# The last product of attention over all 128 rows, with zero rows beside the packed values of a pair of heads

### What is the reference?

```python
def sm_attn(qq, kk, vv):
    s = scale * np.matmul(qq, kk.transpose(0, 1, 3, 2))
    s = s - np.max(s, axis=-1, keepdims=True)
    a = np.exp(s)
    a = a / (np.sum(a, axis=-1, keepdims=True) + 1e-09)
    return np.matmul(a, vv)
# q, k, v: (8, 8, 576, 64) batch, heads, tokens, head size; p: (8, 8, 32, 64); float32
p_packed = sm_attn(p, k, v)                # 32 packed rows for each head
out = sm_attn(q, p_packed, p_packed)       # its last product is where the change acts
x = out.transpose(0, 2, 1, 3).reshape(B * S, H * D)      # 4608 tokens x 512

# feed-forward 1: w_gate, w_val 512 x 1536, w_out 1536 x 512
xn = x / np.sqrt(np.mean(x * x, axis=-1, keepdims=True) + 1e-06) * rms_g
g = xn @ w_gate
x = (g * (1.0 / (1.0 + np.exp(-g))) * (xn @ w_val)) @ w_out
# feed-forward 2: w_in 512 x 2048, w_out 2048 x 512
h = x @ w_in
out = (h * np.cos(h)) @ w_out
```

### What does the change do?

The tiles of the rounded packed values and their rests get one block for each pair of heads instead of one for two pairs. In each block the 64 rows of the pair hold the values and the other 64 rows are zero, set once on GpSimd at the start. The last product then takes all 128 rows of both operands. The rounding on ScalarE and the subtraction on VectorE are two instructions each, one for each half of the rows. The counts that the engines wait for at the start go from 8 to 10.

```diff
--- before.py
+++ after.py
@@ -132,8 +132,8 @@
         ppt = packed("ppt", att, [PAIRS, 2 * NP])
         e2 = packed("e2", att, [CH, H * NP])
         pp = packed("pp", att, [GROUPS, P])
-        pphi = packed("pphi", att, [GROUPS, P], F32R)
-        pplo = packed("pplo", att, [GROUPS, P], F32R)
+        pphi = packed("pphi", att, [PAIRS, P], F32R)
+        pplo = packed("pplo", att, [PAIRS, P], F32R)
         a2hi = packed("a2hi", att, [GROUPS, S], F32R)
         a2lo = packed("a2lo", att, [GROUPS, S], F32R)
         xt = packed("xt", att, [KC, S])
@@ -369,7 +369,8 @@
         def _(pool):
             for tensor, value in (
                     (ident[:], 0.0), (pp[:], 0.0),
-                    (ones[:], 1.0), (a1[:, :, S:CH * P], 0.0), (e2[:, CH - 1, :], 0.0), (eps_col[:], RMS_EPS)):
+                    (ones[:], 1.0), (a1[:, :, S:CH * P], 0.0), (e2[:, CH - 1, :], 0.0), (eps_col[:], RMS_EPS),
+                    (pphi[:].bitcast(F32), 0.0), (pplo[:].bitcast(F32), 0.0)):
                 nc.gpsimd.memset(tensor, value).then_inc(consts, 1)
             pool.wait_ge(consts, 1)
             nc.gpsimd.affine_select(out=ident[:], in_=ident[:], compare_op=ALU.not_equal, fill=1.0, base=0,
@@ -531,12 +532,12 @@
                     pe.wait_ge(pp_lo, b + 1)
                     wait_read(pe, b, A2_USE + 1)
                     wait_read(pe, b, A2_USE + 2)
-                g, rows = c // 2, slice(c % 2 * 2 * NP, (c % 2 + 1) * 2 * NP)
+                g = c // 2
                 for half in range(2):
                     cols = slice(half * HALF, (half + 1) * HALF)
                     bank = enter_ring(b, X_USE + 2 * c + half)
-                    product(bank[:, 0:HALF], pphi[rows, g, :], pplo[rows, g, :], a2hi[rows, g, cols],
-                            a2lo[rows, g, cols], True, True).then_inc(ring_filled, 1)
+                    product(bank[:, 0:HALF], pphi[:, c, :], pplo[:, c, :], a2hi[:, g, cols],
+                            a2lo[:, g, cols], True, True).then_inc(ring_filled, 1)
 
             def sum_squares(b, r):
 
@@ -643,7 +644,7 @@
                     if f >= LAG1:
                         output(u + TILES, FH + f - LAG1)
 
-            pe.wait_ge(consts, 8)
+            pe.wait_ge(consts, 10)
             keep_warm(8)
             phase1(pe, part)
             pe.wait_ge(w_split, W2_FIRST)
@@ -719,7 +720,10 @@
 
             def round_packed(b):
                 wait_read(act, b, PACK_USE)
-                nc.scalar.activation(pphi[:], pp[:], ACT.Copy).then_inc(pp_hi, 1)
+                for i in range(2):
+                    rows = slice(i * 2 * NP, (i + 1) * 2 * NP)
+                    last = nc.scalar.activation(pphi[rows, i:PAIRS:2, :], pp[rows, :, :], ACT.Copy)
+                last.then_inc(pp_hi, 1)
 
             def keep_turned_packed(b):
                 bank = from_ring(b, PP_USE)
@@ -921,7 +925,7 @@
 
             act.wait_ge(consts, 3)
             nc.scalar.activation(half_pi[:], ones[:, 0:1], ACT.Copy, scale=HALF_PI).then_inc(consts, 1)
-            act.wait_ge(consts, 8)
+            act.wait_ge(consts, 10)
             phase1(act, part)
             tiles(act, half2)
             tiles(act, layer2)
@@ -984,7 +988,11 @@
 
             def rest_of_packed(b):
                 dve.wait_ge(pp_hi, b + 1)
-                nc.vector.tensor_tensor(pplo[:], pp[:], pphi[:].bitcast(F32), ALU.subtract).then_inc(pp_lo, 1)
+                for i in range(2):
+                    rows = slice(i * 2 * NP, (i + 1) * 2 * NP)
+                    last = nc.vector.tensor_tensor(pplo[rows, i:PAIRS:2, :], pp[rows, :, :],
+                                                   pphi[rows, i:PAIRS:2, :].bitcast(F32), ALU.subtract)
+                last.then_inc(pp_lo, 1)
 
             def rest_of_probs2(b, k):
                 dve.wait_ge(a2_hi, b * 3 + k + 1)
@@ -1197,7 +1205,7 @@
                         for c in range(KC):
                             rest_of_x(t + 2 * TILES + 1, c)
 
-            dve.wait_ge(consts, 8)
+            dve.wait_ge(consts, 10)
             dve.wait_ge(g_loaded, 16)
             phase1(dve, part)
             tiles(dve, half2)
```

### What does the profiler show before the change?

One profiled execution on the slowest core, in us unless ns is written; L12 is line 12 of the kernel. 1 busy time (PEld: TensorE's weight loads), 2 busy tenths in 40 slices (PEclk: granted clock), 3 DMA queues, 4 the chain that ended last, 5 costly groups with the idle time before them and its releaser, 6 DMA issues.

```text
span 1856.4 us, 25532 instructions
## 1 busy us (share of the span) xinstructions
PE 1831.5 (99%) x9306; PEld 1494.8 (81%) x9306; DVE 1012.2 (55%) x1556; ACT 668.5 (36%) x1081; POOL 482.0 (26%) x399
## 2 busy tenths in 40 slices
PE   8799999999999999999999999999999999999999
PEld 6677777777888888888888878888888888888887
DVE  3754564555454233322222376767767676767675
ACT  2345545544432221211111134343434343434343
POOL 3501111101344343311111632222222222222222
PEclk9999999999999999999999999999999999999999
DMA  6533324330322322211111310010101010101000
GB/s 222 167 128 148 147 73 150 121 122 23 127 98 79 125 97 96 85 68 62 46 50 59 122 57 23 24 46 0 45 0 45 0 45 0 45 0 45 0 23 23
DMA packets 40869, 131.81 MB, mean 71 GB/s; under 512 B 3696, under 2 KB 4720, under 8 KB 32880
## 3 DMA queue, kind: packets, MB, share of 16 engines
q1 hardware_dynamic: 40816, 131.09, 19.5%
HBM read 83.89 MB, written 47.19 MB: 71 GB/s over the span
## 4 chain that ended last, share of the span: by engine, by line
PE 96%; DVE 3%; ACT 1%; issue 0%; POOL 0%; DVEq 0%; ACTq 0%
PE ps L442 31%; PE ps L444 30%; PE ps L443 30%; PE ps L503 1%; PE ps L460 1%; PE ps L636 1%; PE ps L489 1%; PE ps L475 0%; PE ps L545 0%; PE ps L522 0%; ACT xt L745 0%; DVE xraw L1036 0%; DVE xlo L1041 0%; DVE tmp L1016 0%; DVE angle L1175 0%
## 5 line engine op out<-in xcount | busy, mean ns | idle before, releaser
L424 POOL TENSOR_TENSOR glo<-gate,ghi 128x512 fp32r<-128x512 f32 x144 | 191.7, 1331 | 588.5 <-ACT ghi L914 588.5
L395 POOL TENSOR_TENSOR hlo<-prod,hhi 128x512 fp32r<-128x512 f32 x108 | 147.0, 1361 | 700.7 <-ACT hhi L774 700.7
L1046 DVE TENSOR_TENSOR sig<-sig,ps 128x512 f32<-128x512 f32 x108 | 74.2, 687 | 370.9 <-ACT sig L769 370.9
L914 ACT ACTIVATE ghi<-gate 128x512 fp32r<-128x512 f32 x144 | 91.1, 632 | 405.2 <-DVE gate L1184 405.2
L442 PE MATMUL ps<-wout,ghi 128*128 128x512 f32 x576 | 224.8, 390 | 2.6 <-POOL glo L424 2.6
L442 PE MATMUL ps<-xhi,win 128*128 128x512 f32 x576 | 225.2, 391 | 0.0
L444 PE MATMUL ps<-xhi,win 128*128 128x512 f32 x576 | 224.4, 390 | 0.0
L443 PE MATMUL ps<-xlo,win 128*128 128x512 f32 x576 | 224.4, 390 | 0.0
L443 PE MATMUL ps<-wout,ghi 128*128 128x512 f32 x576 | 224.4, 390 | 0.0
L444 PE MATMUL ps<-wout,glo 128*128 128x512 f32 x576 | 224.4, 390 | 0.0
L1167 DVE TENSOR_SCALAR turns<-ps 128x512 f32<-128x512 f32 x144 | 99.4, 690 | 169.5 <-PE ps L444 168.4
(11 more groups left out here) (111 smaller groups left out, 3173.8 us busy)
## 6 DMA issues: line engine op xcount, KB each, us to landing
xraw<-x_scratch SPq DMA_DIRECT2D x17, 1024.0 KB, 5.3
k_sb<-k_t SPq DMA_DIRECT2D x16, 576.0 KB, 5.2
q_sb<-q_t SPq DMA_DIRECT2D x8, 1152.0 KB, 5.1
x_scratch<-xt SPq DMA_DIRECT2D x8, 1152.0 KB, 4.3
xn_scratch<-xraw SPq DMA_DIRECT2D x9, 1024.0 KB, 3.8
part_scratch<-tmp SPq DMA_DIRECT2D x9, 1024.0 KB, 5.1
xraw<-xn_scratch SPq DMA_DIRECT2D x9, 1024.0 KB, 6.8
tmp<-part_scratch SPq DMA_DIRECT2D x9, 1024.0 KB, 4.8
```

The source lines that it names most:

```text
L395: nc.gpsimd.tensor_tensor(hlo[f % RING1][:], prod[f % 2][:], hhi[f % RING1][:].bitcast(F32), ALU.subtract).then_inc(h_lo, 1)
L424: nc.gpsimd.tensor_tensor(glo[f % RING2][:], gate2[f % 2][:], ghi[f % RING2][:].bitcast(F32), ALU.subtract).then_inc(g_lo, 1)
L914: nc.scalar.activation(ghi[e % RING2][:], gate2[e % 2][:], ACT.Copy).then_inc(g_hi, 1)
L1046: nc.vector.tensor_tensor(sig[f % 2][:], sig[f % 2][:], ps[:, GATE_BANK, :], ALU.mult).then_inc(gv_free, 1)
```

### How long did it take before?

| | before |
|---|---|
| time, median of 3 | 1854.01 us (1852.22 to 1857.13) |
| span of the profiled execution | 1856.4 us (its own time is in the same range) |
| TensorE busy | 1831.5 us, 99% |
| VectorE busy | 1012.2 us, 55% |
| ScalarE busy | 668.5 us, 36% |
| GpSimd busy | 482.0 us, 26% |
| TensorE's share of the chain of waits | 96% |
| mean granted clock of TensorE | 0.994 |

### What happened to the run time?

Change in run time: -0.36%.

| | before | after |
|---|---|---|
| time, median of 5 | 1854.32 us (1852.22 to 1857.13) | 1848.40 us (1847.56 to 1848.71) |
| ratio after to before | | 0.9964 (95% interval 0.9953 to 0.9975) |
| span of the profiled execution | 1856.4 us | 1845.7 us |
| TensorE busy | 1831.5 us | 1821.0 us |
| mean granted clock | 0.994 | 0.996 |

What follows compares the result with a forecast made beforehand. The prediction took TensorE to bound the kernel and summed -8.2 us from the bursts, +1.1 from the later start and +0.8 from the rounding to -6.3 us. It forecast 1848 us, range 1844 to 1854 us.

Steps and rivals of the forecast that it cites:

- What bounds the kernel: Where the change acts, TensorE is busy 99% of the span, so time given back there shortens the end one for one.
- The size: Steady bursts of batches 2 to 7: 0.4 us lost at the two ends of each goes, 18 x 0.4 = 7.2 us.
- The wait for the copy out of the ring inside the long burst stays: Inside the longer attention burst, the waits for copies out of the ring were to remain; no gain counted.
- About 1 us from batches 0 and 1: Bursts of the first two batches were to give about 1 us more beyond the 7.2 us.
- The later start: Start-up: two more memsets of 512 elements delay the count TensorE waits for ahead of its first products, about 1.1 us.
- The second rounding instruction: Start-up: rounding in two instructions of about 0.42 us, ahead of the token scores' copy, costs 0.4 us per batch 0 and 1.
- In later batches ScalarE has room for it: After batches 0 and 1, ScalarE was to have room for the doubled rounding; no cost counted.
- The other side: Later start-up and changed TensorE load bring one more lower-clock stretch, some 8 us more, 1856 us; no separate chance given.
- the case that the loss at the ends of a burst belongs to any change of operands: At burst ends, the loss comes from any operand change, not the tile: 1855 us; no separate chance given.

### Why was the prediction right?

The main cause is the change of TensorE's array tile. The last product of attention runs as bursts: 6 or 12 small matmuls back to back between feed-forward products. Each switch between the 128-row and the 64-row tile costs about 0.2 us in the stream of matmuls, and before the change every burst made two of them. Taking all 128 rows removes them. This was shown by parts: with the product over 128 rows alone, without the zero rows and none of the side work, the kernel took 1846.57 us against 1855.62 before; with the side work alone, and the product back on 64 rows, 1856.87 us; with the whole change, 1848.70 us beside them. (The side work is the zero rows, set by two memsets on GpSimd, and the rounding and the subtraction in two instructions each.) That it is the switching and not the 64 rows was shown by putting only one of three matmuls back on 64 rows: the kernel took 1869.75 us, and a burst with four switches 2.02 us, against 1.65 with two and 1.25 with none.

Point by point:

- **What bounds the kernel: TensorE, so that its time is given back one for one.** Right. Six batches became 1.17 us shorter each, 7.0 us, and the rest of the kernel from the first burst of batch 2 on takes 1709 us in the three profiled executions with all products on 128 rows and 1716 us in both with all on 64. The 1.2 us that the three bursts of a batch give up are found whole in the batch.
- **The size: 0.4 us for each of 18 bursts, 7.2 us.** Right: 1.65 to 1.25 us for a short burst. The columns stay at 288 and the interval at 0.13 us, whether 64 or 128 rows are read. The Trainium skill ("TensorEngine Tiling (Array Packing)", Key Properties) says that changing the tiling mode drains TensorE; the traces here agree in so far as each change costs 0.2 us, while a drain as such shows in no row.
- **The wait for the copy out of the ring inside the long burst stays.** Right: the second pair of the burst still starts 0.39 us after the start of the last matmul of the first (460.04 to 460.43 us after, 470.04 to 470.43 us before).
- **About 1 us from batches 0 and 1.** It counted the tile alone, and of that only about 0.4 us is found in batch 1 (0.09 us ahead of its first burst, 0.15 behind it, 0.13 around the second); in batch 0 it does not stand out. But behind the first burst of batch 1 the two profiled kernels with all 64-row products also ran feed-forward products at the lower granted clock, which cost 1.6 us, and the three profiled executions with all products on 128 rows did not. With it the sum is 6.9 + 1.6 + 0.4 = 8.9 us, close to the 9.05 us that the 128 rows alone gained. That these 1.6 us belong to the tile is likely and not shown. For it speaks the mean granted clock of all executions: 0.9951 in the 24 with the product on 64 rows, 0.9968 in the 9 on 128 rows beside them. Two of the 24 had 0.998 all the same; they took 1852.31 and 1853.98 us, still more than the 1848.88 us of the slowest execution of the whole change beside them, which had 0.998 too.
- **The later start: 1.1 us.** Two more memsets delay the constants that TensorE waits for. The mechanism is right, the size was 0.8: TensorE's first products moved from 2.29 to 3.08 us. A memset of 512 elements took 0.52 us, not twice the 0.32 of one of 256, and they follow each other at 0.46 us, so the identity matrix was ready 0.93 us later; and before, TensorE had waited 0.14 us longer for another constant from ScalarE.
- **The second rounding instruction: 0.4 us for each of batches 0 and 1.** Wrong on the path, right on the engine. ScalarE took 0.84 us instead of 0.42, but TensorE runs ten filler matmuls (`keep_warm`) meanwhile. In batch 0 they end at about 22.75 us before and 22.84 after, and the token scores began at 22.68 us before and 22.77 after. In batch 1 the scores began 2.84 us after the rounding did both with one instruction (the 128 rows alone) and with two (the first profile of the whole change), since the filler matmuls took 2.34 us in both. The delay lies in slack that the filler already covers.
- **In later batches ScalarE has room for it.** Wrong for batch 2, right from batch 3 on. In batch 2 the second instruction reaches TensorE through ScalarE's next work and VectorE's: two pieces of the token scores start 0.27 and 0.28 us later, 0.55 us in all. From the first burst of batch 2 on, the kernel with the side work alone takes 1715.9 us against 1716.0 before.
- **The other side: one more stretch at the lower clock, 1856 us.** It did not come; in batch 1 the clock went the other way. The prediction also gave 1855 us for the case that the loss at the ends of a burst belongs to any change of operands. The burst of 1.25 us after excludes it: there the operands still change at both ends.

The total, 1848.4 us against the 1848 foretold, is closer than its terms, and that is in part luck: 1.6 us of gain from the clock was not foreseen, the tile in batches 0 and 1 gave some 0.6 us less than foretold, and the side work was traced at 1.35 us instead of 1.9. The parts found add up to a gain of about 7.5 us (8.9 less 1.35); measured were 5.9 us, and 6.9 us when the whole change ran again beside the partial kernels. By the medians the side work cost 2.1 us against the 128 rows alone, and 1.25 us (interval -0.4 to 3.3) against the kernel before, where 1.9 were foretold. Of it 1.35 us are traced to a cause: 0.8 us for the later start and 0.55 us in batch 2. The remainder may lie in where stretches of low clock fall in the first 80 us, which differ from one profile to the next; that stays open.

### What carries over to other kernels?

Where TensorE bounds the kernel, look at the tile column of neighbouring matmuls and subtract starts across every place where it changes. A short product with half the rows among full ones pays about 0.2 us on the way in and 0.2 us on the way out, and padding it with zero rows to the full tile cost nothing in the matmul itself. Pay for the padding off the path: eight extra instructions on each of two engines cost nothing that could be seen from batch 3 on, and 0.55 us in batch 2, where the work behind them was on TensorE's path; and memsets put ahead of a constant that TensorE waits for cost nearly their full length (0.8 us of delay for 0.92 us of memsets). Convert all of a burst or none of it: one matmul in three left on the other tile was worse than all of them (1869.75 us against 1855.62).

### What did the runs show of the hardware?

- A switch between a 64-row and a 128-row tile costs 0.2 us, as about 0.1 us in each of two gaps: the one before the first matmul in the new tile and the one after it. It goes by the number of switches: a burst of six took 1.25, 1.65 and 2.02 us with none, two and four.
- The number of rows does not change the time of a 288-column matmul in a stream: 0.13 us at 64 and at 128 rows. The same holds on ScalarE, where rounding 64 rows of 256 elements took 416 ns and 128 rows 417 ns.
- The granted clock behind the first burst of batch 1 differed with the tile. In both profiled kernels with all products on 64 rows it was at the lower level, 1.2 GHz, for about eight feed-forward matmuls (0.43 us apart for 512 columns, 0.23 at 2.4 GHz), just behind a burst with a wait of 0.82 us for the copies in its middle. In the three executions on 128 rows, whose wait there was even longer (1.02 us), it stayed at the higher level. With one matmul in three on 64 rows it stayed there too, with a wait of 0.44 us. These are six profiled executions; which property of the burst the clock follows was not isolated.
